# Attention, experts and a gated MLP on one core: the four value products of a pair of heads in two steps instead of four

**Profiler page.** One profiled execution on the slowest core, in us unless ns is written; L12 is line 12 of the kernel. 1 busy time (PEld: TensorE's weight loads), 2 busy tenths in 40 slices (PEclk: granted clock), 3 DMA queues, 4 the chain that ended last, 5 costly groups with the idle time before them and its releaser, 6 DMA issues. The chain is left out here.

```text
span 909.5 us, 17339 instructions
## 1 busy us (share of the span) xinstructions
PE 860.9 (95%) x5920; PEld 729.9 (80%) x5920; DVE 690.6 (76%) x1395; ACT 581.6 (64%) x929; POOL 256.4 (28%) x236
## 2 busy tenths in 40 slices
PE   4899999999999985999999999999999999999998
PEld 4788777878787864788888888888878989889896
DVE  6889788978988836999999899999737645545443
ACT  4778776777677651989899799899734323232230
POOL 4355334444443113131222221222103304041100
PEclk9999999999999996999999999999999999999999
DMA  6333233522342065313655355511024020120101
GB/s 139 86 86 80 67 77 86 140 67 67 78 119 67 25 238 177 114 41 135 215 181 190 132 181 205 195 40 36 20 71 170 1 99 1 47 76 1 47 1 59
DMA packets 44031, 87.66 MB, mean 96 GB/s; under 512 B 7916, under 2 KB 16364, under 8 KB 43696
## 3 DMA queue, kind: packets, MB, share of 16 engines
q1 hardware_dynamic: 38400, 74.27, 26.8%
q0 software_dynamic: 4080, 9.71, 3.1%
q10 hardware_dynamic: 1472, 2.69, 1.1%
HBM read 74.32 MB, written 15.99 MB: 99 GB/s over the span
## 5 line engine op out<-in xcount | busy, mean ns | idle before, releaser
L485 ACT COPY probs_t<-banks 128x512 f32<-128x512 f32 (+1 forms) x192 | 104.9, 559 | 49.0 <-PE banks L596 41.3
L1321 DVE TENSOR_TENSOR up_low<-w,up_high 128x1024 fp32r<-128x1024 f32 x100 | 118.4, 1222 | 10.9 <-ACT up_high L1226 8.8
L741 DVE TENSOR_REDUCE max_tau<-banks 128x1 f32<-128x576 f32 x144 | 107.2, 745 | 22.8 <-PE banks L538 21.4
L1325 DVE TENSOR_TENSOR down_low<-w,down_high 128x1024 fp32r<-128x1024 f32 x100 | 117.7, 1218 | 8.2 <-ACT down_high L1248 7.9
L439 ACT ACTIVATE w<-banks,max_tau 128x576 f32<-128x576 f32 x144 | 107.2, 745 | 23.6 <-DVE max_tau L741 23.5
L1248 ACT CAST down_high<-w 128x1024 fp32r x100 | 104.9, 1055 | 21.2 <-PE banks L1384 20.9
L1226 ACT CAST up_high<-w 128x1024 fp32r (+1 forms) x100 | 103.4, 1053 | 13.0 <-PE banks L1384 12.0
L537 PE MATMUL banks<-w_in_low,w_in_high 128*128 128x288 f32 x256 | 86.7, 353 | 14.0 <-DVE w_in_high L720 9.6
L1165 POOL DMA_INDIRECT y_rows_dram<-y_slot,ids x25 | 27.6, 1103 | 237.1 <-ACT y_slot L1260 227.6
L627 PE MATMUL banks<-probs_t,v_pair 128*64 128x144 f32 x1280 | 91.9, 291 | 0.7 <-ACT probs_t L485 0.7
L1382 PE MATMUL banks<-down_high,hidden_t_high 128*128 128x512 f32 x200 | 83.3, 416 | 1.3 <-ACT y_slot L1260 1.3
(11 more groups left out here) (254 smaller groups left out, 2125.7 us busy)
## 6 DMA issues: line engine op xcount, KB each, us to landing
w<-in_w SPq DMA_DIRECT2D x16, 2048.0 KB, 9.3
w<-in_q SPq DMA_DIRECT2D x30, 288.0 KB, 5.5
k_in<-in_k SPq DMA_DIRECT2D x16, 288.0 KB, 4.2
v_pair<-in_v SPq DMA_DIRECT2D x16, 256.0 KB, 2.7
x_rows_dram<-w SPq DMA_DIRECT2D x4, 1024.0 KB, 4.6
out<-y SPq DMA_DIRECT2D x8, 512.0 KB, 2.8
w<-in_k SPq DMA_DIRECT2D x14, 288.0 KB, 4.1
y<-y_rows_dram SPq DMA_DIRECT2D x3, 1024.0 KB, 6.0
```

Source lines behind the costliest of these rows:

```text
L485: nc.scalar.copy(out, src).then_inc(evacuated, 1)
L741: nc.vector.tensor_reduce(max_tau[:, n % 4, 0:1], scores(n), AX_XY, ALU.max, negate=True).then_inc(maxed, 1)
L1321: nc.vector.tensor_tensor(up_parts[1][j][:], raw_up(e, j), up_parts[0][j][:].bitcast(F32), ALU.subtract).then_inc(up_low, 1)
L1325: nc.vector.tensor_tensor(down_parts[1][j][:], raw_down(e, j), down_parts[0][j][:].bitcast(F32), ALU.subtract).then_inc(down_low, 1)
```

**Old kernel.**

| what | value |
|---|---|
| time, median of 3 | 913.47 us |
| profiled execution, its span | 911.23 us, 909.5 us |
| TensorE matmul busy | 860.9 us, 95% of the span |
| VectorE busy | 690.6 us, 76% |
| ScalarE busy | 581.6 us, 64% |
| from 50 to 100 us: TensorE, VectorE, ScalarE busy | 49.80, 43.60, 39.13 us |
| from 250 to 300 us: TensorE, VectorE, ScalarE busy | 48.50, 42.18, 36.99 us |
| row maximum, VectorE (L741), mean of one | 745 ns |
| mask, VectorE (L755), mean of one | 807 and 808 ns |
| exponential, ScalarE (L439), mean of one | 745 ns |
| emptying a bank, ScalarE (L485), mean of one | 559 ns |

**Computes.**

```python
scores = scale * np.matmul(q, k.transpose(0, 1, 3, 2))
thresh = np.max(scores, axis=-1, keepdims=True) - tau
scores = np.where(scores >= thresh, scores, -1000000000.0)
scores = scores - np.max(scores, axis=-1, keepdims=True)
attn = np.exp(scores)
attn = attn / (np.sum(attn, axis=-1, keepdims=True) + 1e-09)
x = np.matmul(attn, v)               # the value product; then heads side by side
...                                  # each row goes to one of 8 experts, chosen by x and,
...                                  # by a gate, by the row before it; then a gated MLP
```

**Change tried.** The pieces i = 0, 1, 2, 3 of a pair's value product stood in the steps 14, 16, 18 and 20 counted from the pair's first unit. They now stand in 14, 14, 18 and 18. Counted within the nine steps of a pair (0 to 8), where pieces of the pair before fall into those of the next, pieces 0 and 1 are both in step 5 (the second was in 7) and pieces 2 and 3 both in step 0 (the fourth was in 2). The steps 1, 2, 3, 4, 6, 7 and 8 have none. The items' number and their work are the same.

```diff
     for p in range(ALL_PAIRS):
         for i in range(PIECES):
-            per_step[W * p + PV_AT + 2 * i].append(("pv", i, p))
+            per_step[W * p + PV_AT + 4 * (i // 2)].append(("pv", i, p))
     return per_step
```

**Outcome.** New time over old: 1.0145, so slower.

The changed kernel takes 925.87 us (median of 4, 924.19 to 927.21), against 913.19 us for the kernel before in the same runs: 12.7 us more, ratio 1.0145 (95% interval 1.0124 to 1.0165).

What follows compares the result with a forecast made beforehand. TensorE, never resting in the attention stage, was taken as the bound. Net losses of 1.0 us in each of three pairs without routing and 0.6 us in twelve with routing, 3.0 + 7.2 = 10 us, gave 923 us, range 912 to 933.

Steps and rivals of the forecast that it cites:

- The loss at the place of the fourth product: Where the fourth product stood, TensorE's next but one score step must wait for a late VectorE mask, 0.7 us.
- The light steps: In the three light steps behind the first double step, TensorE waits for masks before reusing score slots, 0.7 us.
- The hand-overs: On TensorE, fewer changes between products and other work give back perhaps 0.4 us.
- The sum of a plain pair: Net loss of 1.0 us in each of three pairs without routing, 3.0 us in all.
- Pairs with routing: 0.6 us lost in each of twelve, 7.2 us; TensorE already waits for VectorE and transposes fill some light steps.
- The case for a gain: Lumps fit the three score slots, waits for products' outputs vanish: 6 us gained, 907 us; chance of faster 0.13.

**Why the prediction was right.**

The forecast was 923 us, between 912 and 933; the change took the kernel from 913.19 to 925.87 us. A pair of heads goes through nine steps, 0 to 8; the change moved one value product from step 7 to step 5 and one from step 2 to step 0, where each stands behind another.

- **The main cause.** In step 1 of a pair ScalarE scales the next pair's q, 1.17 us, and the exponential of unit 2 and the emptying of a bank stand behind it in its order. In the kernel before, TensorE worked on the fourth value product in step 2 meanwhile. With that product moved to step 0, TensorE came to step 3 early and waited, 0.94 us in a plain pair (one without routing). With the scaling moved from ScalarE to VectorE in both kernels, the change cost 1.4 us (916.96 against 915.56 us) instead of 12.7 us, and 0.25 us in a plain pair instead of 1.01 us; with it on GpSimd in both, nothing (924.73 against 925.17 us), and 0.21 us in a plain pair. These 0.2 us are what the uneven steps cost a plain pair without the scaling. So the greater part of the 12.7 us hangs on where q is scaled: 11.3 us by the totals with VectorE, some 9 us if the 2.3 us that the changed kernel gained there in two pairs, where the moved scaling met GpSimd's work, are not counted.
- **The loss at the place of the fourth product: right, and larger.** The prediction put 0.7 us on TensorE waiting for a late mask there. Steps 3 and 4 took 1.04 us longer. The wait that the trace names is for the bank that ScalarE empties; the mask ended 0.4 us after that and would have held the next scores as long. The prediction saw the late exponential, but not what made it late, which was the lever.
- **The light steps: right in kind, too large.** It gave 0.7 us a pair to TensorE waiting for masks in the light steps behind the two products of step 5. Steps 7 and 8 lost 0.07 and 0.37 us: 0.44 us.
- **The hand-overs: right.** It took 0.4 us back for fewer changes between products and other work. The doubled steps grew by 2.48 us, the two steps that lost a product shrank by 2.94 us apart from the waits: 0.46 us.
- **The sum of a plain pair** was forecast at 1.0 us and is 1.05 us (18.09 against 17.04 us from the same point to the same point). The terms were each off by up to 0.34 us with opposite signs, so that a sum so close is in part luck.
- **Pairs with routing: under-sized.** The forecast was 0.6 us each. In the second batch of routing the four pairs lost 1.10, 2.03, 0.32 and 0.52 us, 1.0 us on average, and most of the excess is in the second of them. There the second product of step 5 waited 1.72 us for the bank of the transposes just ahead, which ScalarE emptied late because VectorE's choice of experts had delayed the exponential; the prediction had no term for this. But that wait is only where the lateness was paid. With q scaled on VectorE it was still 0.86 us, and the change cost 0.28 us in this pair: most of this pair's loss came with the scaling on ScalarE, by way of the exponential and of GpSimd's work, which follows the scaling and then ran beside VectorE's choice of experts.
- **Where the profiled 14.9 us lie.** Three plain pairs gave 3.0 us, as forecast; eleven pairs with routing 10.6 us, where 0.6 us each would have been 6.6; the first pair, for which the prediction had no term, 2.7 us, part of it with the clock at half speed; and the last steps of the attention, which make no scores any more, took 1.5 us back.
- **The case for a gain** had the waits for the products' outputs vanish. The 2.9 us at the row transposes did; 1.8 us of such waits stood at other transposes afterwards, and new waits outweighed what was gained.
- **Not settled.** Doubling only the products of step 0 took 929.39 us, more than the whole change. In its profiled execution some 5.5 us went with a granted clock that was lower than in the others at two places, and what let it fall there is not shown. Doubling only those of step 5 cost 7.6 us, by its trace mainly because ScalarE then came to the scaling before the DMA had brought q and waited 0.85 us in a plain pair; a lower clock behind the attention had a part in it here too (3 us of the profiled execution). The costs of the two halves don't add up to that of the whole.

**What to carry to other kernels.**

Before work is moved out of a step, look at what the other engines do behind it in their own order: here a 1.17 us instruction on an engine that is not the bottleneck cost a plain pair 0.27 us while the bottleneck had a product to work on (17.07 against 16.80 us), and 1.03 us when it hadn't (18.08 against 17.05 us). An evenly spread filler can cover two things at once, here a load on its way and a late exponential, and moving either half exposes one of them. When a helper operation turns out to be the lever, move it in both kernels, so that its own price isn't taken for that of the change.

**What the runs showed of the hardware.**

- VectorE's scan of 8 x 576 elements, with two inputs in SBUF, took 1.35 us in the kernel before and 3.67 us when it began 0.26 us after a GpSimd subtraction of 2.71 us. A cast of 128 x 5 elements took 0.17 us before and 2.38 us when it began 0.27 us after such a subtraction of 2.62 us; it ended with it. The Trainium skill, "SBUF — State Buffer", section "Who interferes with whom", says that a VectorE instruction with two SBUF inputs contends with a GpSimd instruction that reads SBUF, and that one in a two-port mode, which a cast can enter, shares a pair of ports with GpSimd: whichever comes first holds it for its whole length, and the other blocks. Both rows agree. They were held for about the same time, 2.2 and 2.3 us, so the delay went by what was left of GpSimd's instruction and not by the size of VectorE's own.
- Scaling 128 x 1152 elements took 1.17 us on ScalarE, 0.75 us on VectorE and 3.15 us on GpSimd, where the cast of the same tile took 1.15 us.
- Two value products of 20 matmuls one behind the other took 2.60 us until the next scores (65.77 to 68.37 us), one took 1.37 us: the second adds 1.23 us. Between the two the trace shows no idle time of the weight loads; at the change to and from a single product in the kernel before they stood idle for 0.17 and 0.20 us (59.23 and 60.60 us).
- TensorE's granted clock fell to 0.50 (1.2 GHz) behind its waits of 4.2 to 4.9 us in the two kernels with the scaling on VectorE, and in one kernel (only the products of step 0 doubled) behind waits of 1.19 and 0.51 us. The work behind such a wait is slower too: the scores of a pair's last unit took 1.24 us there, and 0.72 us at full clock.
